# Attention and experts on one core: probabilities transposed by crossing partitions and 32x32 blocks instead of by TensorE

**Trace summary.** How to read it: one execution, slowest core, us unless ns; L and a number is a source line. 1 busy time by engine, 2 the same in 40 slices (tenths; PEclk the granted TensorE clock), 3 DMA queues, 4 the chain that set the end, 5 groups by cost and what they waited for, 6 DMA issues and landing times.

```text
span 818.5 us, 14547 instructions
## 1 busy us (share of the span) xinstructions
PE 805.9 (98%) x5319; PEld 530.3 (65%) x5320; DVE 451.1 (55%) x646; ACT 439.7 (54%) x875; POOL 366.0 (45%) x357
## 2 busy tenths in 40 slices
PE   7999999999999999999999999999999999999997
PEld 6787877878878778788788777633433433433433
DVE  5786776756757757767877655622332332332332
ACT  4776765866866767767667662234324324324321
POOL 4975666657647647557558512011221221221221
PEclk9999999999999999999999999999999999999999
DMA  6543253243243242334562004977715385010010
GB/s 232 174 137 99 71 161 101 65 154 103 71 147 102 77 142 88 120 127 120 188 218 46 16 1 157 332 249 231 234 48 182 118 254 180 28 44 20 27 41 30
DMA packets 52550, 100.95 MB, mean 123 GB/s; under 512 B 25406, under 2 KB 25936, under 8 KB 52499
## 3 DMA queue, kind: packets, MB, share of 16 engines
q1 hardware_dynamic: 48643, 88.85, 33.9%
q0 software_dynamic: 3568, 10.23, 3.9%
q10 hardware_dynamic: 288, 1.18, 0.4%
HBM read 90.78 MB, written 9.99 MB: 123 GB/s over the span
## 4 chain that ended last, share of the span: by engine, by line
PE 96%; DVE 1%; ACT 1%; DMA 1%; issue 0%; POOL 0%; ACTq 0%; POOLq 0%
PE psum L596 16%; PE psum L635 15%; PE psum L1460 15%; PE psum L666 14%; PE psum L1482 14%; PE psum L623 4%; PE psum L702 2%; PE psum L650 2%; PE psum L1472 2%; PE psum L684 2%; PE psum L1395 2%; PE psum L670 2%; PE psum L1386 1%; PE psum L1448 1%; PE psum L1496 1%; DVE negmax L981 1%
## 5 line engine op out<-in xcount | busy, mean ns | idle before, releaser
L981 DVE TENSOR_REDUCE negmax<-psum 128x1 f32<-128x1152 f32 x144 | 195.4, 1358 | 64.9 <-PE psum L596 45.6
L596 PE MATMUL psum<-kstack,qstack 128*128 128x384 f32 x756 | 165.5, 354 | 0.2
L635 PE MATMUL psum<-ident,probs 128*128 128x128 f32 x1152 | 159.5, 274 | 0.7 <-ACT pT L767 0.4
L767 ACT ACTIVATE pT<-psum 128x512 f32<-128x512 f32 x192 | 114.6, 597 | 56.0 <-PE psum L635 54.1
L635 PEld LDWEIGHTS psum<-ident,probs 128*128 128x128 f32 x1152 | 134.0, 140 | 14.2 <-issue 6.2
L596 PEld LDWEIGHTS psum<-kstack,qstack 128*128 128x128 f32 x756 | 127.8, 190 | 0.9 <-ACT probs L775 0.7
L1462 PE MATMUL psum<-second,xgT 128*64 128x512 f32 x288 | 127.6, 595 | 0.0
L1460 PE MATMUL psum<-wbuf,xgT 128*64 x288 | 127.5, 595 | 0.0
L775 ACT ACTIVATE probs<-psum,negmax 128x768 f32<-128x768 f32 x128 | 115.6, 903 | 17.8 <-DVE negmax L981 17.6
L1484 PE MATMUL psum<-second,shared 128*64 128x512 f32 x272 | 119.5, 592 | 0.0
L1482 PE MATMUL psum<-wbuf,shared 128*64 x272 | 119.5, 592 | 0.0
(11 more groups left out here) (266 smaller groups left out, 1050.5 us busy)
## 6 DMA issues: line engine op xcount, KB each, us to landing
wbuf<-in_w SPq DMA_DIRECT2D x64, 512.0 KB, 4.3
qraw<-in_q_t SPq DMA_DIRECT2D x31, 576.0 KB, 3.9
kraw<-in_k_t SPq DMA_DIRECT2D x30, 576.0 KB, 3.9
vraw<-in_v_t SPq DMA_DIRECT2D x16, 576.0 KB, 4.2
x_rows<-x_out SPq DMA_DIRECT2D x32, 128.0 KB
second<-in_w SPq DMA_DIRECT2D x8, 512.0 KB, 6.1
kraw<-in_k_t ACTq DMA_DIRECT2D x2, 576.0 KB, 3.7
x_rows<-x_out SPq DMA_DIRECT2D x32, 16.0 KB
```

Of the source, the lines that this page charges most:

```text
L596: last = nc.tensor.matmul(dst[:, third, 0:THIRD], qstack[p % 2][:, part, tile_cols(side, i)], kstack[p % 2][:, side, third * THIRD:(third ...
L635: last = nc.tensor.transpose(dst[:, i * P:(i + 1) * P], probs[side][:, i, c * P:(c + 1) * P], ident[:])
L767: nc.scalar.activation(pT[:, c, :], bank(f, c), ACT.Copy).then_inc(bank_free(f, c), 1)
L981: nc.vector.tensor_reduce(negmax[:, p % 2, col:col + 1], slot(f, i)[:, :, 0:THIRD], AX.XY, ALU.max, negate=True).then_inc(max_ready, 1)
```

**Starting point.**

| | before |
|---|---|
| median of 3 runs | 819.4 us (818.95 to 819.89) |
| span of the profiled execution | 818.5 us |
| TensorE busy (PE), and its weight loads (PEld) | 805.9 us (98%), 530.3 us (65%) |
| VectorE busy (DVE) | 451.1 us (55%) |
| ScalarE busy (ACT) | 439.7 us (54%) |
| GpSimd busy (POOL) | 366.0 us (45%) |
| mean DMA rate | 123 GB/s, 100.95 MB |
| chain that ended last | PE 96%, DVE 1%, ACT 1%, DMA 1% |

**Task.**

```python
q_pool = q.reshape(B, H, S // 2, 2, D).mean(axis=3)          # B 4, H 8, S 1152, D 64: 576 queries a head
scores = D ** -0.5 * np.matmul(q_pool, k.transpose(0, 1, 3, 2))
attn = np.exp(scores - scores.max(-1))
attn = attn / (attn.sum(-1) + 1e-9)
x = np.matmul(attn, v)                                        # heads side by side: x is 4 x 576 x 512
# experts: 8 of them, 512 -> 1024 -> 512
logits = x @ w_gate
local_gate = sigmoid(x @ w_local)
# token s takes argmax(logits) if s == 0 or local_gate < 0.5, else the expert of token s - 1
out = softmax(logits)[e] * (np.maximum(x @ w1[e], 0) @ w2[e])
```

**Modification.** TensorE no longer transposes the four full tiles. The exponentials are written in an order of four parts: part `to` holds, for each of the nine chunks of 128 keys, the keys `32 * to` to `32 * to + 31`. For each half of a head (two tiles) SyncE issues four DMAs from SBUF to SBUF; DMA `to` takes part `to` of all 128 query partitions and writes it to the 32 partitions `32 * to` onwards, four query partitions to each, in runs of 2304 bytes. VectorE then transposes 32 x 32 blocks of what has arrived (`crossed`) into `pT`, a third of the keys and two tiles at a time, six such instructions a head. The weighing with V is done in three parts, one for each third of the keys, and comes two heads behind the scores instead of one; so there is one phase more. `probs` is a ring of three half heads. ScalarE no longer copies transposed probabilities; it takes over the copies of the output and of the tail from VectorE. The tail's transposes stay on TensorE. The sums of q are kept in place in `qraw`, which gives up the tile `qsum`, and the orders of some small steps (loads, stores, the weights of an early expert) are moved to fit. The diff is cut to its core.

```diff
-LAST = HEADRUNS + 1
-OUT_AFTER = 5
-CODES_AFTER = 5
+LAST = HEADRUNS + 2
+HALVES = 2
+PER = FULL // HALVES
+SUB = 32
+PARTS = P // SUB
+THIRDS = 3
+TC = KC // THIRDS
...
     kstack = [sb(f"kstack{i}", [P, 2, SEQ], F32R) for i in range(2)]
-    probs = [sb(f"probs{side}", [P, FULL, SEQ]) for side in range(2)]
+    probs = [sb(f"probs{n}", [P, PARTS, PER, KC, SUB]) for n in range(RING)]
+    crossed = [sb(f"crossed{half}", [P, PARTS, PER, KC, SUB]) for half in range(HALVES)]
     probs_tail = sb("probs_tail", [P, SEQ])
     negmax = sb("negmax", [P, 2, QT])
     rowsum, rowsum_rest = sb("rowsum", [P, 2, QT]), sb("rowsum_rest", [P, 2, QT])
     denom = sb("denom", [P, QT])
     recip = sb("recip", [P, QT])
-    pT = sb("pT", [P, KC, BANK])
+    pT = sb("pT", [P, THIRDS, FULL, TC, P])
     pT_tail = sb("pT_tail", [P, KC, 2, TAIL])
     oT, oT_tail = [sb(f"oT{i}", [P, BANK]) for i in range(2)], sb("oT_tail", [P, 2 * TAIL])
...
+    def wait_probs_crossed(eng, head, half):
+        n = HALVES * head + half - RING
+        if n >= 0:
+            eng.wait_ge(crossed_in[n % HALVES], 16 * PARTS * (n // HALVES + 1))
+
+    def wait_crossed(eng, head, half):
+        eng.wait_ge(crossed_in[half], 16 * PARTS * (head + 1))
+
+    def wait_turned(eng, head, half, third):
+        eng.wait_ge(turned[half], THIRDS * head + third + 1)
 
     def slot(f, name):
...
+        def cross(head, half):
+            for i in range(PER):
+                wait_round_used(sp, head, PER * half + i)
+            if head:
+                wait_turned(sp, head - 1, half, THIRDS - 1)
+            for to in range(PARTS):
+                sp.dma_start(crossed[half][to * SUB:(to + 1) * SUB].rearrange("b of i c a -> b of (i c a)"),
+                             probs_of(head, half)[:, to].rearrange("p i c a -> p (i c a)")).then_inc(crossed_in[half], 16)
+
         def early_clear():
...
-            if side == 1 and 2 <= p < NPAIR:
-                wait_turn(sp, 2 * (p - 2) + 2, "o_tail")
-                load_v(p)
+            if side == 1 and 2 <= p - 1 < NPAIR:
+                wait_turn(sp, 2 * (p - 1), "o_tail")
+                load_v(p - 1)
+            if f == EARLY_FROM + 2:
+                early_rows_back()
+            if scored(f):
+                cross(f, 0)
+                cross(f, 1)
             if p + 1 < NPAIR:
                 sp.wait_ge(q_split, 2 * (p - 1) + side + 1)
...
@@ -419,10 +462,11 @@
                 early_choice()
             if f == EARLY_FROM + 6:
                 early_weights(0)
-            if f == EARLY_FROM + 8:
-                early_weights(2)
             if f == EARLY_FROM + 7:
                 early_slots()
+            for n in range(1, DC):
+                if f == EARLY_FROM + 7 + n:
+                    early_weights(n)
             if f == EARLY_FROM + 12:
...
-        def turn(f, c):
-            side = (f - 1) % 2
-            dst = bank(f, c)
-            wait_bank(pe, f, c)
-            if c == 0:
-                wait_round_used(pe, f - 1, FULL - 1)
-            for i in range(FULL):
-                last = nc.tensor.transpose(dst[:, i * P:(i + 1) * P], probs[side][:, i, c * P:(c + 1) * P], ident[:])
-            last.then_inc(turn_full, 1)
-
         def turn_codes(f):
             wait_bank(pe, f, "codes")
...
 
-        def weigh(f):
-            g = f - 1
-            p, side = g // 2, g % 2
+        def weigh(f, third):
+            head = f - 2
+            p, side = head // 2, head % 2
             v = vraw[p % 2][:, side]
-            dst = bank(f, "o")
-            wait_bank(pe, f, "o")
-            if side == 0:
-                pe.wait_ge(v_loaded[p % 2], 16 * (p // 2 + 1))
-            for c in range(KC - 1):
-                half = c % 2
-                if c == KC - 3:
-                    wait_turn_used(pe, f, KC - 3)
-                    wait_turn_used(pe, f, KC - 2)
-                nc.tensor.matmul(dst[half * DH:(half + 1) * DH, :], v[:, c, :], pT[:, c, :], start=(c < 2), stop=False)
-            wait_turn_used(pe, f, KC - 1)
+            dst = bank(f, "o").rearrange("p (i q) -> p i q", q=P)
+            if third == 0:
+                wait_bank(pe, f, "o")
+                if side == 0:
+                    pe.wait_ge(v_loaded[p % 2], 16 * (p // 2 + 1))
+            for half in range(HALVES):
+                wait_turned(pe, head, half, third)
+            for c in range(TC - 1):
+                nc.tensor.matmul(dst[c * DH:(c + 1) * DH], v[:, third * TC + c, :], pT[:, third, :, c, :], start=(third == 0), stop=False)
             for half in range(2):
-                cols = slice(half * BANK // 2, (half + 1) * BANK // 2)
-                last = nc.tensor.matmul(dst[half * DH:(half + 1) * DH, cols], v[:, KC - 1, :], pT[:, KC - 1, cols],
-                                        start=False, stop=True)
-            last.then_inc(turn_full, 1)
+                tiles = slice(half * PER, (half + 1) * PER)
+                last = nc.tensor.matmul(dst[half * DH:(half + 1) * DH, tiles], v[:, third * TC + TC - 1, :], pT[:, third, tiles, TC - 1, :],
+                                        start=False, stop=(third == THIRDS - 1))
+            last.then_inc(part_weighed if third < THIRDS - 1 else o_full, 1)
 
...
@@ -717,65 +750,56 @@
         for f in PHASES:
             if f < 2:
                 first_score(f)
+            elif scored(f):
+                score(f, 0)
+            if tail_weighed(f):
+                weigh_tail(f)
             if weighed(f):
-                turn(f, 0)
-            if scored(f) and f >= 2:
-                score(f, 0)
-            if weighed(f):
-                turn(f, 1)
-                turn(f, 2)
+                weigh(f, 0)
             if scored(f):
                 score(f, 1)
             if f == 0:
                 keep_warm(12)
-            if weighed(f):
-                turn(f, 3)
-                turn(f, 4)
             if scored(f):
                 score(f, 2)
             if weighed(f):
-                turn(f, 5)
+                weigh(f, 1)
             if f == LAST:
                 early_transposes(pe)
             if projected(f):
-                output(f, "out", (2, 3) if f % 2 else (0, 1))
+                output(f, "out", (0, 1) if f % 2 else (2, 3))
             if f == LAST:
                 output(f, "out_last", (0, 1))
             if scored(f):
                 score(f, 3)
-            if f == EARLY_FROM + 1:
-                turn_codes(f)
             if f == 0:
                 keep_warm(8)
             if weighed(f):
-                turn(f, 6)
-                turn(f, 7)
+                weigh(f, 2)
+            if f == EARLY_FROM + 1:
+                turn_codes(f)
             if scored(f) and f % 2:
                 score_tail(f)
-            if weighed(f) and f % 2 == 0:
+            if tail_turned(f):
                 turn_tail(f)
-            if weighed(f):
-                turn(f, 8)
-                weigh(f)
-                if f % 2 == 0:
-                    weigh_tail(f)
 
 
     def act_program(act):
-        def save_t(f, c):
-            wait_turn(act, f, c)
-            nc.scalar.activation(pT[:, c, :], bank(f, c), ACT.Copy).then_inc(bank_free(f, c), 1)
+        def by_part(f, i, chunks):
+            return probs_of(f, i // PER)[:, :, i % PER, chunks].rearrange("p to c a -> p c to a")
 
         def take_exp(f, i):
             p, side = f // 2, f % 2
             col = 2 * i + side
             if f == 0 and i == 0:
                 act.wait_ge(rests_zeroed, 1)
+            if i % PER == 0:
+                wait_probs_crossed(act, f, i // PER)
             act.wait_ge(max_ready, QT * p + side * FULL + i + 1)
-            nc.scalar.activation(probs[side][:, i, 0:2 * THIRD].rearrange("p (a b) -> p a b", a=2), slot(f, i)[:, 0:2, 0:THIRD],
+            nc.scalar.activation(by_part(f, i, slice(0, 2 * TC)), slot(f, i)[:, 0:2, 0:THIRD],
                                  ACT.Exp, bias=negmax[:, p % 2, col:col + 1], scale=1.0,
                                  accum_out=rowsum[:, p % 2, col:col + 1]).then_inc(two_banks_free[ROUNDS[f, i] % 2], 1)
-            nc.scalar.activation(probs[side][:, i, 2 * THIRD:SEQ], slot(f, i)[:, 2, 0:THIRD],
+            nc.scalar.activation(by_part(f, i, slice(2 * TC, KC)), slot(f, i)[:, 2, 0:THIRD],
                                  ACT.Exp, bias=negmax[:, p % 2, col:col + 1], scale=1.0,
...
+
+        def save_tail(f):
+            wait_round(act, f, "tail_t")
+            nc.scalar.activation(pT_tail[:].rearrange("p c s d -> p (c s d)").rearrange("p (a b) -> p a b", a=3),
+                                 slot(f, "tail_t")[:, :, 0:THIRD], ACT.Copy).then_inc(slot_free(f, "tail_t"), 1)
+
+        def save_o_tail(f):
+            wait_turn(act, f, "o_tail")
+            nc.scalar.activation(oT_tail[:], bank(f, "o_tail")[:, 0:2 * TAIL], ACT.Copy).then_inc(bank_free(f, "o_tail"), 1)
 
         act.dma_start(kraw[:, 0], k_t[0, 0]).then_inc(k_loaded[0], 16)
```

(132 more changed lines are left out.)

90 lines of the change are left out of this document (45 added, 45 removed).

**Forecast.** VectorE and the DMA queues were both to bound the attention at about 25 us a pair, 27 with stalls instead of 30.1; 819 - 50 + 8 for one more phase at the end = 777 us, range 735 to 840.

**Effect.** New time over old: 1.474, so slower.

The changed kernel takes 1206.3 us (1204.9 to 1211.1 over four runs) beside 819.2 us for the kernel before (818.6 to 819.9). The ratio is 1.474, with a 95% interval of 1.472 to 1.476: 387 us slower. In the experiments a time without a ratio is that of a single execution; the four of the changed kernel differ by up to 6 us.

The account below looks back on a forecast made before the run.

Parts of the forecast that it names:

- The price of the crossing: Attention, DMA engines: at 321 GB/s the crossing adds 4.7 MB a pair, 14.7 us, to the 10.2 they have: 25 us.
- The sentence on the other side: Attention: 32-partition DMAs at two thirds of the loads' rate or less, 32 us a pair, about 858 us; slower had 0.23.
- The stalls of 2 us a pair: Attention: VectorE and the DMA queues hand work to each other in turn, priced at 2 us of stalls a pair.
- VectorE's transposes: Attention: twelve transposes of 768 elements a pair at 0.9 to 1.0 us each, together 11 to 12 us.
- 25 to 26: Attention, VectorE's us a pair: 21.0 now, about 7 less for copies, 11 to 12 more for transposes.
- TensorE's 10 us a pair: Attention: taking 72 transposes a pair, 0.138 us each, off TensorE saves about 10 us a pair.
- 27 was forecast: Attention: a pair of heads takes 27 us instead of 30.1, 50 us less over 16 pairs.
- the 20 us that were forecast for it: Attention: TensorE needs some 20 us a pair once 72 transposes are gone.

**Why the prediction was wrong.**

**The main cause.** The four DMAs a half head gather four source partitions into each of 32 destination rows, in runs of 2304 bytes, and this form of transfer runs at 125 GB/s with all DMA engines busy, where the same bytes from row to row run at 387. At that pace 75 MB hold the attention. With the store moved out of the way and the transposes written in order, the kernel took 1063.5 us with the real crossing and 859.3 us with the same bytes copied row to row: 204 us. On the changed kernel itself that swap alone was worth 220 us (1206.3 against 986.4), and the attention ended 234 us earlier. It takes away the narrow destination together with the fold. Alone, a narrow destination without a fold moved 221 to 231 GB/s, so it explains a part, and no run separates the two inside the kernel.

**The price of the crossing: the step that failed first.** The prediction took the rate of the loads, 321 GB/s, for the crossing, which made 14.7 us a pair and a limit of 25 us. At the measured 125 GB/s the 4.7 MB take 38 us, with the loads' 10.2 that is 48 us a pair; measured were 52.6, with the DMA engines at 0.86. (The two don't simply add: with the store issued earlier, and the engines full, a pair took 42.8.) The sentence on the other side named transfers into 32 partitions that run slower than the loads, at 22 us and 858 us in all. That is the price of the narrow destination, 21 us by the measured 221 GB/s; the fold on top of it was in neither sum. A row that gives a rate gives it for its own shape only: loads of 128 rows from HBM say nothing on a transfer that gathers partitions inside SBUF.

**The stalls of 2 us a pair.** They were a guess with no wait behind it. The diff showed one: the store of x_out went behind both crossings in SyncE's queue, while VectorE must see it done before it writes the next pair. VectorE waited 133.8 us for it. With the store issued between the two crossings and nothing else changed, the kernel took 1060.6 us, 145.7 less. This is the second cause, and it needed no chip to be seen: each wait in an in-order queue delays all that stands behind it. Store and crossing overlap. With row-to-row copies the wait for the store was 90.5 us, so a third of it came with the slow crossings; and with the early store and crossings of 16 KB together the kernel took 899.2 us, 307 less, where the two savings alone (145.7 and 220.6) would add up to 366.

**VectorE's transposes.** Priced at 0.9 to 1.0 us by the rates of a reduction and a copy, they took 1.56. The estimate was right for a transpose that writes in order (0.95 to 0.98) and wrong for one that writes every fourth element. Twelve a pair are 7 us more than forecast, 32 us a pair for VectorE and not 25 to 26. Little of that was on the path. With the writes in order the changed kernel took 1197.5 us instead of 1206.3, and its attention ended 30 us earlier, for 116 us less of transposes; the other 22 us went into an experts' stage with more matmuls, as the tokens fell to the experts differently. With crossings of 16 KB and the early store it counted for more: 899.2 against 851.3 us.

**TensorE's 10 us a pair.** This step was half right. With small crossings, the early store and transposes in order, a pair took 26.6 us between 105 and 292 us, and 27.3 with all bytes copied row to row; 27 was forecast. But TensorE did not fall to the 20 us that were forecast for it: it was busy for 24.6 us of the 26.6, as long as VectorE. And when a quarter of the transposes was taken off, in the kernel before and with the DMA engines half idle, 2.5 us less work a pair brought nothing: 30.5 us a pair and 833.5 us in all. Nearly all of the 2.5 us came back as waits of TensorE (10 us in 140), three quarters of them for copies and outputs of VectorE, which has the new transposes beside them, and a quarter for exponentials. Whether TensorE's transposes had only filled time in which it would have waited anyway is not shown by this: moving the same work about in that version was worth 37 us, and no run shows where that ends.

**The rest.** Even with fold, store and strided writes all out of the way it was 859.3 us, not 777. Of the 40 us above the kernel before, 24 are in the attention (last output at 525.7 against 501.9 us), where the pairs from 300 us on, beside the early routing, took longer. Another 15 are in the experts' stage, which had 304 instead of 288 of its matmuls in a group, since that run's weighing is of other values. Moving the routing's round trips in SyncE's queue made a similar kernel 11 us slower, so the cause of the slow stretch stays open. Open too is why the crossing is slow. In runs of 576 bytes the same fold kept the DMA engines busy for 0.37 of the time at 115 GB/s, less than pieces without a fold in runs of 2304 bytes at that pace (0.48 at 116). So the fold is slow only together with something else, of which the length of the runs and full engines are the candidates.

**What to carry to other kernels.**

Price a transfer by a row of the same shape at both ends; if none exists, time that shape alone first, runs and all, since here the factor was three with every DMA engine busy. When a queue gets new entries that wait for a later phase, go through everything behind them and ask who waits for it. Work taken from the engine that is always busy is worth its time only if the engines that get it don't make that engine wait: here 2.5 us taken from TensorE came back as waits, mostly for VectorE. And where an edit changes values, look whether later stages get other work, before a difference of 10 or 20 us is read.

**What the runs showed of the hardware that was not expected.**

- Gathering source partitions into one row, in runs of 2304 bytes: 128 partitions into 32 rows 125 GB/s, 128 into 64 rows 128 GB/s, both with the DMA engines full. The same partitions row to row 387, 32 rows to 32 rows 226 to 231, 32 rows spread to 128 209, HBM to 32 rows 221, SBUF to HBM 387 and HBM to SBUF 428. The gathering reached 150 in runs of 1152 bytes, and 157 when ScalarE issued half of it. In runs of 576 bytes it was held to 115 by SyncE's issue, with the DMA engines at 0.37. Why it is slow in long runs was not found. The Trainium skill (SBUF — State Buffer, Door 1: The DMA port swizzle) says that a transfer's rate depends on how many of 16 ports its partitions reach; partitions of one half alone, such as 0 to 31 or 0 to 63, reach eight, for which it gives about 218 GB/s. The 221 and the 226 to 231 lie close to that; the 125 is far below it, so that rule alone doesn't give the rate of the gathering.
- A VectorE transpose of 768 elements a partition in 32 x 32 blocks took 978 ns when it wrote in order and 1528 ns when it wrote every fourth element; reading in runs of 96 elements instead of one run cost nothing (979). The Trainium skill (Vector Engine (DVE) Microarchitecture Reference, 3.8 The reshape front-end and per-opcode configuration) says that the transpose sustains one element per cycle per lane. No run here has the length of a cycle; but the two forms differ by 1.56, so the one with the strided write doesn't sustain what the other does.
- TensorE's granted clock was 0.76 between 200 and 340 us in the changed kernel, where the kernel before has 1.00. It is a mean over stretches at 2.4 and at 1.2 GHz. At 406 to 412 us, with TensorE busy, it was 1.00. TensorE stopped at 413.5 us to wait for exponentials; from 416 to 432 us the granted clock was 0.50 (1.2 GHz), though TensorE had begun again at 425.5, and from 434 on 1.00. A score matmul took 406 ns in the changed kernel instead of 353. What the slower clock cost in time no run separates.
- SyncE needed 0.60 to 0.67 us to issue a DMA between SBUF and SBUF, whether of 288 KB or of 72 KB. Beside full DMA engines two stores of 16 KB took it 10.5 us, where beside row-to-row copies none took more than 0.94.
